# Three load slots a chunk, one array of tables, w_theta split and the first mix tiles placed elsewhere in a three-layer kernel

**Trace summary.** One profiled execution on the slowest core, in us unless ns is written; L12 is line 12 of the kernel. 1 busy time (PEld: TensorE's weight loads), 2 busy tenths in 40 slices (PEclk: granted clock), 3 DMA queues, 4 the chain that ended last, 5 costly groups with the idle time before them and its releaser, 6 DMA issues.

```text
span 385.3 us, 5954 instructions
## 1 busy us (share of the span) xinstructions
PE 368.3 (96%) x2490; PEld 345.0 (90%) x2490; DVE 185.3 (48%) x277; ACT 118.6 (31%) x189; POOL 92.9 (24%) x70
## 2 busy tenths in 40 slices
PE   7569999996899999999999999999999999999997
PEld 6458787875799999999999998899899999999996
DVE  2647786773599224211265542460461229167514
ACT  1407463543663311111223312437136311112100
POOL 2212374431589310000005330019115000000000
PEclk9989999998999999999999999999999999999999
DMA  7945564560044300000002140004100000000314
GB/s 218 358 132 179 191 195 135 166 219 0 27 139 127 107 27 3 0 2 0 0 2 83 54 138 2 0 0 136 56 2 0 0 2 0 2 0 3 123 41 165
DMA packets 15723, 29.20 MB, mean 76 GB/s; under 512 B 2256, under 2 KB 4432, under 8 KB 15696
## 3 DMA queue, kind: packets, MB, share of 16 engines
q1 hardware_dynamic: 15696, 28.82, 23.0%
HBM read 25.67 MB, written 3.15 MB: 75 GB/s over the span
## 4 chain that ended last, share of the span: by engine, by line
PE 93%; DMA 2%; DVE 2%; issue 1%; SPq 0%; POOL 0%; ACT 0%
PE bank L461 74%; PE bank L435 9%; PE bank L410 3%; PE bank L372 3%; PE bank L423 1%; DMA q_in<-in_qT 1%; PE bank L404 1%; PE bank L387 1%; DMA k_in<-in_k 1%; DVE wtheta_lo L670 1%; POOL ks L807 0%; DVE am L694 0%; DVE x L677 0%; DVE frac L729 0%; DVE whole L725 0%
## 5 line engine op out<-in xcount | busy, mean ns | idle before, releaser
L461 PE MATMUL bank<-wtok,ring 128*128 128x384 f32 x576 | 102.1, 338 | 3.4 <-DVE ring L715 3.4
L461 PEld LDWEIGHTS bank<-wtok,ring 128*128 128x128 f32 x576 | 101.2, 190 | 3.9 <-DVE ring L715 3.6
L461 PE MATMUL bank<-wsg_hi,ring 128*128 128x384 f32 x192 | 48.9, 334 | 0.0
L461 PEld LDWEIGHTS bank<-wsg_hi,ring 128*128 128x128 f32 x192 | 34.7, 188 | 0.0
L715 DVE TENSOR_TENSOR ring<-x,ring 128x768 fp32r<-128x768 f32 x16 | 17.8, 1117 | 31.9 <-ACT ring L590 31.9
L461 PE MATMUL bank<-ring,wch_hi 128*128 128x384 f32 x128 | 32.5, 334 | 0.0
L461 PE MATMUL bank<-ring,wout_hi 128*128 128x384 f32 x128 | 32.5, 334 | 0.0
L461 PE MATMUL bank<-ring,win_hi 128*128 128x384 f32 x128 | 32.5, 334 | 0.0
L820 POOL TENSOR_TENSOR win_lo<-stage,win_hi 128x512 fp32r<-128x512 f32 x8 | 13.2, 1660 | 78.8 <-ACT win_hi L607 78.8
L461 PE MATMUL bank<-wsg_lo,ring 128*128 128x384 f32 x96 | 32.1, 334 | 0.0
L461 PE MATMUL bank<-win_hi,ring 128*128 128x512 f32 x96 | 29.9, 389 | 0.0
(11 more groups left out here) (78 smaller groups left out, 586.9 us busy)
## 6 DMA issues: line engine op xcount, KB each, us to landing
q_in<-in_qT SPq DMA_DIRECT2D x12, 256.0 KB, 2.8
kT_in<-in_kT SPq DMA_DIRECT2D x12, 256.0 KB, 3.1
k_in<-in_k SPq DMA_DIRECT2D x12, 256.0 KB, 4.1
v_in<-in_v SPq DMA_DIRECT2D x12, 256.0 KB, 4.5
outT<-x SPq DMA_DIRECT2D x16, 192.0 KB, 1.9
stage<-in_w_tok_rT SPq DMA_DIRECT2D x6, 384.0 KB, 4.3
stage<-in_w_tok_iT SPq DMA_DIRECT2D x6, 384.0 KB, 3.0
stage<-in_w_sgT SPq DMA_DIRECT2D x6, 384.0 KB, 3.1
```

The lines of the kernel that those rows point to most:

```text
L461: mm = pe.matmul(banks[n][:, 0:cols], still[a], move[w], start=(k == 0 and j == 0), stop=(k == p.k - 1 and j == 2))
```

**Old kernel.**

- measured, median: 387.76 us
- the profiled execution's own time: 387.12 us
- its span: 385.3 us
- PE busy: 368.3 us (96%)
- DVE / ACT / POOL busy: 185.3 / 118.6 / 92.9 us
- chain that ended last: PE 93%, DMA 2%, DVE 2%, issue 1%
- L461, the wide phases' matmuls, in the chain: 74%
- bytes moved: 29.20 MB, mean 76 GB/s

**Reference program.**

```python
# attention (linear, with decay): B=2, H=8, S=768, head size 64
gamma = 1.0 - 2.0 ** (-5.0 - arange(H));  scale = 1.0 / sqrt(64)
for t in range(S):
    state = gamma * state + einsum('bhd,bhe->bhde', k[:, :, t], v[:, :, t])
    y[:, :, t] = scale * einsum('bhd,bhde->bhe', q[:, :, t], state)
x = y as (B, S, 512)

# first layer: w_theta, w_ch are 512 x 512; w_tok_r, w_tok_i are 768 x 768
theta = x @ w_theta
zr, zi = x * cos(theta), x * sin(theta)
u = x + einsum('ts,bsd->btd', w_tok_r, zr) + einsum('ts,bsd->btd', w_tok_i, zi)
x = u + maximum(u @ w_ch, 0.0)

# second layer: w_in is 512 x 1024, w_sg 768 x 768, w_out 512 x 512
h = gelu_tanh(x @ w_in);  u, v = h[..., :512], h[..., 512:]
v_n = (v - mean(v)) / sqrt(var(v) + 1e-6) * g_ln
v_s = einsum('ts,bsd->btd', w_sg, v_n) + b_sg[None, :, None]
out = x + (u * v_s) @ w_out
```

**Patch.**

- The input slots of q, kT, k and v go from 2 to 3. k_in moves from the region of the ring to the region of wtok.
- Identity, k_decay, k_state_decay and state_decay become one array of 128 x 204 floats, loaded by one DMA that ACT issues first; the loads on SyncE stand in another order, with q_decay ahead of chunk 1 and chunk 2's q and kT ahead of w_theta.
- ACT splits w_theta one chunk earlier, DVE ahead of the mask of chunk 2. The first theta waits for each tile of w_theta on its own, and stands ahead of chunk 2's delta on TensorE.
- The first two ring tiles are split one chunk earlier on ACT and DVE. Mix tile 0 (four banks) stands ahead of both last thetas, tile 1 (four banks) between them.
- Four warming matmuls instead of five. YDEAD, worked out from the region's size, goes from 5 to 6.

```diff
--- before.py
+++ after.py
@@ -11,6 +11,7 @@
 
 
 
+import itertools
 from contextlib import ExitStack
 
 import numpy as np
@@ -27,12 +28,12 @@
 
 
 def build(nc, qT, kT, k, v, w_theta, w_tok_rT, w_tok_iT, w_ch, w_in, g_ln, w_sgT, b_sg, w_out,
-          q_decay, k_decay, k_state_decay, state_decay, identity, outT):
+          q_decay, tables, outT):
     B, CHUNKS = k.shape[0], k.shape[1]
     D = k.shape[3]
-    H = k_decay.shape[1]
+    PAIRS = D // P
+    H = 2 * PAIRS
     HD = D // H
-    PAIRS = D // P
     S = CHUNKS * P
     T = B * S
     DT = D // P
@@ -46,8 +47,8 @@
     ROUND = float(3 << 22)
     EPS = 1e-6
 
-    IN_SLOTS, STAGE, RING, AHEAD = 2, 4, 5, 3
-    WARM, WARM_COLS = 5, 256
+    IN_SLOTS, STAGE, RING, AHEAD = 3, 4, 5, 3
+    WARM, WARM_COLS = 4, 256
 
     ctx = ExitStack()
     with ctx:
@@ -101,10 +102,13 @@
         gate = tok2.take("gate", [P, 2, HALF])
 
         small = Region(at_small, nc.sbuf_usable_end if isinstance(nc.sbuf_usable_end, int) else 229344)
-        ident = small.take("ident", [P, P])
-        kdec = small.take("kdec", [P, H])
-        ksdec = small.take("ksdec", [P, CHUNKS, H])
-        sdec = small.take("sdec", [P, CHUNKS - 1, PAIRS])
+        TABLES = P + H + CHUNKS * H + (CHUNKS - 1) * PAIRS
+        consts = small.take("consts", [P, TABLES])
+        ends = list(itertools.accumulate((P, H, CHUNKS * H, (CHUNKS - 1) * PAIRS)))
+        ident = consts[:, 0:ends[0]]
+        kdec = consts[:, ends[0]:ends[1]]
+        ksdec = consts[:, ends[1]:ends[2]].rearrange("p (c h) -> p c h", c=CHUNKS)
+        sdec = consts[:, ends[2]:ends[3]].rearrange("p (c m) -> p c m", c=CHUNKS - 1)
         gcol = small.take("gcol", [P, DT])
         bias = small.take("bias", [P, S])
         stats = small.take("stats", [P, NCH, 6])
@@ -115,16 +119,16 @@
         rstd = small.take("rstd", [P, NCH])
 
 
-        EARLY = 2
+        EARLY, HEAD = 2, 4
         a1 = Region(at_ring + EARLY * 2 * S * 4, at_stage)
         q_in = a1.take("q_in", [P, IN_SLOTS, PAIRS * P])
         kT_in = a1.take("kT_in", [P, IN_SLOTS, PAIRS * P])
-        k_in = a1.take("k_in", [P, IN_SLOTS, D])
         v_in = a1.take("v_in", [P, IN_SLOTS, D])
         a2 = Region(at_tok + PRE * 2 * S * 4, at_small)
         am = a2.take("am", [P, 2, PAIRS, P])
         ks = a2.take("ks", [P, 2, D])
         st = a2.take("st", [P, 2, PAIRS, HD])
+        k_in = a2.take("k_in", [P, IN_SLOTS, D])
         cmask = a2.take("cmask", [P, 2, PAIRS, P])
         qdec = a2.take("qdec", [P, DT, P])
         YDEAD = (a2.offset - at_tok) // (2 * S * 4)
@@ -150,12 +154,9 @@
             return sems[name]
 
         qdec_in = sem("qdec_in")
-        kdec_in = sem("kdec_in")
         cmask_filled = sem("cmask_filled")
         cmask_ready = sem("cmask_ready")
-        ksdec_in = sem("ksdec_in")
-        sdec_in = sem("sdec_in")
-        ident_in = sem("ident_in")
+        consts_in = sem("consts_in")
         late_in = sem("late_in")
         q_arrived = [sem(f"q_arrived{n}") for n in range(IN_SLOTS)]
         kT_arrived = [sem(f"kT_arrived{n}") for n in range(IN_SLOTS)]
@@ -325,24 +326,22 @@
                 src = theta_tiles[n][0] if n < DT else weights[n - DT][1]
                 sp.dma_start(stage[:, slot, 0:src.shape[1]], src).then_inc(stage_in[slot], 16)
 
-            sp.dma_start(kdec[:, :], k_decay).then_inc(kdec_in, 16)
             load_scores(0)
-            sp.dma_start(ksdec[:, :, :], k_state_decay).then_inc(ksdec_in, 16)
             load_values(0)
+            sp.dma_start(qdec[:, :, :], q_decay).then_inc(qdec_in, 16)
             load_scores(1)
             load_values(1)
-            sp.dma_start(sdec[:, :, :], state_decay).then_inc(sdec_in, 16)
-            sp.dma_start(qdec[:, :, :], q_decay).then_inc(qdec_in, 16)
+            load_scores(2)
             for n in range(DT):
                 load_weight(n)
-            sp.dma_start(ident[:, :], identity).then_inc(ident_in, 16)
+            load_values(2)
             for i in range(IN_SLOTS, NCH):
                 load_scores(i)
                 load_values(i)
-                if i == 3:
+                if i == 4:
                     for n in range(DT, DT + PRE):
                         load_weight(n)
-                if i == 5:
+                if i == 6:
                     sp.dma_start(gcol[:, :], g_ln).then_inc(late_in, 16)
                     sp.dma_start(bias[:, :], b_sg).then_inc(late_in, 16)
             for n in range(DT + PRE, DT + len(weights)):
@@ -416,20 +415,20 @@
 
                 pe.wait_ge(x_stored, i + 1)
                 if i == 0:
-                    pe.wait_ge(ident_in, 16)
+                    pe.wait_ge(consts_in, 16)
                 if i >= 1:
                     pe.wait_ge(xn_stored, i)
                 for m in range(DT):
-                    mm = pe.transpose(bank_xn[:, m * P:(m + 1) * P], x[:, m, i * P:(i + 1) * P], ident[:, :])
+                    mm = pe.transpose(bank_xn[:, m * P:(m + 1) * P], x[:, m, i * P:(i + 1) * P], ident)
                 mm.then_inc(xn_done, 1)
 
             def theta(i):
                 pe.wait_ge(xl_ready, i + 1)
-                if i == 0:
-                    pe.wait_ge(wtheta_ready, DT)
                 if i >= 1:
                     pe.wait_ge(frac_ready, i)
                 for m in range(DT):
+                    if i == 0:
+                        pe.wait_ge(wtheta_ready, m + 1)
                     hi, lo = xh[:, i % 2, m * P:(m + 1) * P], xl[:, i % 2, m * P:(m + 1) * P]
                     for n, (a, w) in enumerate(((hi, wtheta_hi), (hi, wtheta_lo), (lo, wtheta_hi))):
                         mm = pe.matmul(bank_theta[:, :], a, w[:, m, :], start=(m == 0 and n == 0),
@@ -482,15 +481,16 @@
                     elif n == 7:
                         pe.wait_ge(frac_ready, NCH)
 
-                if only:
-                    wait_tile(0)
-                    for n in range(only):
-                        wait_bank(n)
-                        part(0, n)
+                if only is not None:
+                    wait_tile(only)
+                    for n in range(HEAD):
+                        if only == 0:
+                            wait_bank(n)
+                        part(only, n)
                     return
                 for k in range(p.k - 2):
                     wait_tile(k)
-                    for n in range(begun if k == 0 else 0, p.n_banks):
+                    for n in range(HEAD if k < begun else 0, p.n_banks):
                         if k == 0:
                             wait_bank(n)
                         mm = part(k, n)
@@ -515,21 +515,24 @@
                 mm = pe.matmul(bank_theta[:, 0:WARM_COLS], st[:, 0, 0:2, :].rearrange("p m e -> p (m e)"), st[:, 0, :, :].rearrange("p m e -> p (m e)")[:, 0:WARM_COLS], start=True, stop=True)
             mm.then_inc(pe_warm, 1)
 
-            HEAD = 4
-            for i in range(NCH + 2):
-                if i < NCH:
-                    scores(i)
-                    if i % CHUNKS < CHUNKS - 1:
-                        delta(i)
-                if i == NCH:
-                    wide(phases[0], only=HEAD)
+            for i in range(NCH):
+                scores(i)
+                if i != 2 and i % CHUNKS < CHUNKS - 1:
+                    delta(i)
                 if i >= 2:
                     x_rows(i - 2)
                     theta(i - 2)
-                if i < NCH:
-                    outputs(i)
-
-            wide(phases[0], begun=HEAD)
+                if i == 2:
+                    delta(i)
+                outputs(i)
+
+            wide(phases[0], only=0)
+            x_rows(NCH - 2)
+            theta(NCH - 2)
+            x_rows(NCH - 1)
+            wide(phases[0], only=1)
+            theta(NCH - 1)
+            wide(phases[0], begun=2)
             for p in phases[1:]:
                 wide(p)
 
@@ -544,6 +547,8 @@
 
         @block.scalar
         def _(act):
+            act.dma_start(consts[:, :], tables).then_inc(consts_in, 16)
+
             def split_wtheta(n):
                 act.wait_ge(stage_in[n], 16)
                 act.activation(wtheta_hi[:, n, :], stage[:, n, 0:D], ACT.Copy, scale=INV_2PI).then_inc(wtheta_hi_ready, 1)
@@ -609,7 +614,7 @@
             for i in range(NCH + 2):
                 if 1 <= i <= NCH:
                     store_xh(i - 1)
-                if i == 2:
+                if i == 1:
                     for n in range(DT):
                         split_wtheta(n)
                 if i >= 3:
@@ -619,7 +624,7 @@
                     store_xn(i - 2)
                 if 5 <= i < 5 + PRE:
                     split_weight(i - 5)
-                if i == NCH - 1:
+                if i == NCH - 2:
                     for r in range(EARLY):
                         split(r)
             for n in range(PRE, YDEAD):
@@ -658,9 +663,9 @@
             dve.memset(st[:, 0, :, :], 0.0).then_inc(state_zeroed, 1)
 
 
-            dve.wait_ge(kdec_in, 16)
+            dve.wait_ge(consts_in, 16)
```

(23 more changed lines are left out.)

**Outcome.** The edit saved 3.5% of the run time.

The changed kernel takes 374.55 us (median of 4 runs, 374.47 to 374.9) against 387.98 us (387.15 to 389.28): a ratio of 0.9653, 95% interval 0.9625 to 0.9681, so 13.4 us less. The profiled execution took 374.47 us with a span of 372.7 us; 12.6 us of span are won.

What follows compares the result with a forecast made beforehand. The prediction took TensorE to bound the kernel, its chain of waits 93% PE. From 387.8 us it took 5.5 at the start and 5.7 at the end, giving 376.6, rounded up to 377.0 us; range 373.5 to 381.0 us.

Steps and rivals of the forecast that it cites:

- The place: Change acts where TensorE still stands idle, at both ends of the attention stage; everything later is PE-bound and only shifts.
- The start: Start of the attention stage: first theta earlier, ending near 19 to 21 us against outputs at 26.94; about 5.5 us.
- That x: Start: the second x, after which DVE splits w_theta, put at about 14.2 to 14.9 us, splits at 14.9 to 18.2.
- The feared delay of the loads: Start: 0.6 MB more stand before the last w_theta tile, roughly 1.5 us at 380 GB/s.
- The end: End of the attention stage, 86.80 to 101.90 us: 6.3 us of waits and low clock removable, net 5.7 us.
- the low clock of the first mix matmuls: End: the first twelve mix matmuls took 3.92 us instead of 2.1, counted within the 6.3 us.
- the term for what comes back: End: tile 2's ring split follows cosine 11, 4.8 us behind last theta, with 4.2 us of matmuls covering; 0.6 us returns.
- the prediction's slow outcome: Tables and extra loads delay masks and w_theta 6 us, tile 2 starves the mix another 6; 389 us, slower chance 0.02.
- small waits: Whole kernel: the sum of 376.6 us was rounded up to 377.0 us for small new waits.

**Why the prediction was right, and where its terms were off.**

The main cause of the 13.4 us: TensorE bounds the kernel, and at both ends of the attention stage it stood idle and then ran at the lower clock. Its idle time fell from 17.0 to 7.1 us and its busy time from 368.3 to 365.6. The larger share came from splitting w_theta and starting the first theta earlier. With w_theta's split and the first theta alone put back to their old places, the kernel took 381.35 us instead of 374.55, 6.8 us; with the old end of the stage put back 380.15, 5.6 us (one of its four executions, with a mean granted clock of 1.000 instead of 0.991, took 378.06, so some 2 us of the 5.6 are clock); with the old tables and load order 375.6, 1.05 us; with two load slots 375.44, 0.9 us. The four add up to 14.4 us against 13.4 for all of it. A fifth part works the other way: one more w_tok tile split early, which by itself costs 1.0 us (below). So the parts hardly overlap. The fifth warming matmul was not put back by any run.

**The place was right.** The prediction said that only the two ends of the attention stage would change and all else would shift. Between the outputs of chunk 2 and those of chunk 11 both kernels need 59.9 us.

**The start was put at 5.5 us and gave 8.5.** The mechanism held: chunk 2's scores no longer wait for a slot, x of chunk 0 no longer waits for q_decay (stored at 9.22 us, 11.44 before), DVE splits w_theta straight behind the second x. Two sizes were off. That x came at 12.9 us, where the prediction said 14.2 to 14.9; it had not carried through that the second chunk's mask also moves up once the first x stands earlier. And the prediction's 5.5 us lie near the low end of what its own terms give, 5.3 us with the first theta at the lower clock and 7.3 at the higher; it ran at the higher, 2.4 GHz. The granted clock is 1.00 in all windows from 0 to 36 us, where before it was 0.72 from 20 to 25, behind 3.8 us of idling. With only w_theta's order put back it was 0.52 there and theta took 5.04 us against 2.75, so 2.3 of that run's 6.8 us are clock. The Trainium skill, "TensorE: Matmul & The Clock Gate", section "What's actually happening", knows only two levels, 1.2 and 2.4 GHz. The trace agrees: in the kernel before, the matmuls of the first theta start 0.43 us apart up to 25.64 us and 0.23 us apart from there on, as in all later thetas.

**The feared delay of the loads did not come.** The prediction had 0.6 MB more ahead of w_theta cost up to 1.5 us. ACT got its first w_theta tile at 12.11 us, and DVE, not the loads, then paced the four splits (13.49 to 16.83 us). They ended a little late for the last quarter of theta, 0.24 us of waiting: three of them took 0.68 us each and the fourth 1.53, because it started at 15.30 us while GpSimd was making ks, k times its decay (14.86 to 16.28 us). That is the same effect as at the end, told next.

**The end was put at 6.3 us gross and 5.7 net, and gave 6.3 gross and 4.1 net.** The 3.39 us for the first ring tile (zr or zi, split into two parts for the mix), 1.16 us for frac (the fraction of theta, made by DVE before the next theta may start) and the low clock of the first mix matmuls all went, as said. The step that failed is the term for what comes back: 0.6 us by the prediction, 2.2 us in the trace. The prediction reckoned 4.8 us from the last theta to ring tile 2; the trace has 6.1 (88.97 to 95.06 us). The 4.8 leave about 0.7 us for DVE's half, and DVE took 1.92 us for it, because GpSimd was subtracting a w_tok tile at the same time. When GpSimd was made to pause there, DVE took 0.69 us, the stretch 4.86 us and the kernel 372.88 us, 1.7 us less than the changed kernel. Somewhat less than half of the 2.2 us is a side effect that stood in the prediction's slow outcome (at up to 6 us) but not in its sum: the moved k_in makes one more w_tok tile split ahead of the last zr. With that undone alone the kernel took 373.52 us, 1.0 us less. The 1.7 and the 1.0 don't add up, since both shorten the wait for the same tile.

**The sum.** The prediction of 377.0 us was 2.5 us too high: 3.0 us more came from the start, 1.6 less from the end, 0.4 had been added for small waits, and the measured medians differ by 13.4 us where the traces differ by 12.6. The profiled execution of the kernel before was a short one (387.12 us against the median of 387.98, at a mean granted clock of 0.991); those measured beside the experiments had longer spans at 0.977 to 0.990. The measured 374.55 us lies in the range of 373.5 to 381.0. The two errors have opposite signs: that the total came so close is partly luck, and only the landmarks in the traces show both.

Left open: whether the 0.7 us still lost between the last theta and tile 2 with GpSimd paused can be covered, and how the 6.8 us divide between the earlier splits and the wait by tile. An estimate from the trace for the latter: had theta waited for the last split (16.83 us) and then taken its 2.75 us, it would have ended near 19.6 us instead of 17.85, 1.7 us later. No run here tried either.

**What to carry to other kernels.**

Where the bounding engine idles for a few microseconds, price the clock with the wait: here 3.8 us of waiting for w_theta carried a theta of 4.42 us in place of 2.76 behind it. When one operand is needed in parts, let the consumer wait part by part and have the producer make it ahead of work that nobody waits for yet; the two together were worth 6.8 us here, the third load slot 0.9. For a chain that passes over DVE at the moment when it becomes critical, take DVE's time beside what GpSimd does then, not its median elsewhere.

**What the runs showed of the hardware that I had not expected.**

A subtraction of 128x512 with both inputs in SBUF takes DVE 0.69 us when GpSimd is still, 1.92 us when it starts during GpSimd's subtraction for a w_tok tile, and 1.37 us when it starts during GpSimd's product for zr. In both disturbed cases it ended 0.54 to 0.56 us after GpSimd's instruction did (95.01 after 94.45; 94.52 after 93.98). The changed kernel has two more such cases, the last split of w_theta (1.53 us, ended at 16.83 after 16.28) and this product for zi (ended at 92.78, after a subtraction on GpSimd that ran from 90.36 to 92.22 us):
```profile
91.29 1.49 DVE L724 TENSOR_TENSOR zi<-xn,sin 128x512 f32<-128x512 f32 x1 [0.70 <-ACT sin L574]
92.16 2.29 POOL L824 TENSOR_TENSOR wtok<-stage,wtok 128x768 fp32r<-128x768 f32 x1
```
It looks as if DVE were held until GpSimd was through, not slowed in proportion. DVE's subtraction for frac, which reads one input from PSUM, took its usual 0.69 us from 89.90 us on, although a GpSimd subtraction (88.56 to 90.42) was running when it started. The Trainium skill, "SBUF — State Buffer", section "Who interferes with whom", says that a DVE instruction with two SBUF inputs contends with a GpSimd instruction that reads SBUF, and calls the contention an exclusive lock. The trace agrees in these four disturbed cases and in the undisturbed ones. GpSimd pays too: its zr, started while DVE was at the split, took 1.72 us in the changed kernel and 1.28 with DVE idle beside it, and the w_tok subtraction above, started while DVE was at zi, 2.29 us where the two before it took 1.86.
